# Seven-product down steps for all three tile pairs of the second layer, with GpSimd making the down factors

## The diff under test

All three pairs of the second layer go through the loop with `live` and `deferred` (NV = 3, K_V = 8). The plain `gather`, the split of `w_out_b` by ACT and DVE and their block sums are gone. GpSimd makes the seven down factors of each of the eight block pairs (`make_down`) in 18 elementwise steps with 13 DMAs of its own, in the place of `outs`: two before the first layer's third tile is copied out, two before the fourth, and four beside `k` 0 to 7. The six row blocks of the first layer's last pair are all copied out in step k = 8, before `live(8, 0)`. The last six deferred products of the last pair are done one 128-token unit after the other over all steps, not step by step over all units, and a join waits for its units alone.

```diff
-    NV = NW - 2
-    K_V = 2 * PER
+    NV = NW - 1
+    K_V = PER
...
         @block.gpsimd
...
+            def make_down(m):
+                s, nf, nh = 18 * m, 4 * m, 6 * m
...
+                load(0, down_ab, w_out_b[2 * m])
+                load(1, down_c, w_out_b[2 * m + 1][:, HALF:2 * HALF])
...
+                down_round(full_hi, down_a, s)
+                down_rest(full_lo, down_a, full_hi, s + 1)
+                keep_full(0, s + 2)
+                down_rest(down_a, down_b, down_a, s + 2)
+                pool.wait_ge(down_here[1], 16 * (m + 1))
+                down_rest(down_b, down_c, down_b, s + 3)
+                down_round(down_high, down_b, s + 4)
+                down_rest(down_b, down_b, down_high, s + 5)
+                keep_parts(6, down_b, s + 6)
+                pool.wait_ge(full_kept, 16 * (nf + 1))
...
+            for m in range(PER):
+                if m in (0, 2, 4):
+                    pool.wait_ge(stored, 16 * (2 + m // 2))
+                make_down(m)
...
         @block.tensor
...
+            def last_deferred():
+                for u in range(3):
+                    for c in range(2, PER):
+                        q = turn(NV - 1, LIVE + 1, c)
...
+                        for m, (gi, wi) in enumerate(((0, 0), (0, 1), (1, 0))):
+                            mm = pe.matmul(unit(2, u), parts[q % 8][:, gi, u * 128:(u + 1) * 128],
+                                           w_ring[q % RING][:, HALF * wi:HALF * (wi + 1)],
...
+                    mm.then_inc(last_units, 1)
...
-            for n in range(2, PER):
-                deferred(NV - 1, 1, n)
+            last_deferred()
...
             def live(k, i):
...
                     if v == 0:
-                        pe.wait_ge(rows_act, 2 * NOB)
+                        pe.wait_ge(rows_act, NOB)
...
         # copy_out(t), on ACT and on DVE
                 if t >= 1:
                     act.wait_ge(stored, 16 * t)
+                if t >= 2:
+                    act.wait_ge(full_kept, 64 * (2 * t - 2))
+                    act.wait_ge(high_kept, 96 * (2 * t - 2))
...
         # ACT in step k = K_V
                 keep_chain(k, 2)
                 if k == K_V:
-                    rows_copied(1, 3)
+                    rows_copied(0)
...
                 live_high(k, 1)
                 if k == K_V:
-                    rows_copied(1, 4)
-                    rows_copied(1, 5)
+                    for n in range(1, NOB):
+                        rows_copied(n)
...
             def join(v, n, wide, of, i):
-                dve.wait_ge(f_used, turn(v, i, PER - 1) + 1)
+                if v == NV - 1 and i == 5:
+                    dve.wait_ge(last_units, 2 if wide.start == 0 else 3)
+                else:
+                    dve.wait_ge(f_used, turn(v, i, PER - 1) + 1)
```

More of the change, by code:

```diff
@@ L79, in build @@
     NP = len(PIECES)
-    PIECES += [(1, f) for f in range(NF)]
     place = {piece: n for n, piece in enumerate(PIECES[:NP])}
@@ L165, in by_act @@
         return k > K_V
[L167 to L196, removed]
     def products(w):
@@ L260, in build @@
         total = [plain_mem[:, at:at + 3 * HALF] for at in (4608, 7424, 10624, 11392)]
[L261 to L264, removed]
+        down_a, down_b, down_c = (plain_mem[:, 10624 + HALF * n:10624 + HALF * (n + 1)] for n in range(3))
+        down_ab = plain_mem[:, 10624:11136]
+        down_full = plain_mem[:, 11392:11904]
+        down_high = plain_mem[:, 11904:12160]
+        rows_out = [plain_mem[:, at:at + 512] for at in (3072, 3584, 4096, 5760, 7424, 7936)]
         zeros = relu[:, 0, 0:128]
@@ L342, in build @@
         h_under = sem("h_under")
[L343 to L347, removed]
+        down_here = [sem(f"down_here{n}") for n in range(3)]
+        down_step = sem("down_step")
+        full_kept = sem("full_kept")
+        high_kept = sem("high_kept")
         w_here = [sem(f"w_here{n}") for n in range(RING)]
@@ L354, in build @@
         joined = sem("joined")
+        last_units = sem("last_units")
         out_stored = sem("out_stored")
@@ L680, in _ @@
                 slot(c)
-            rows = out.rearrange("(t a p) d -> t p a d", p=128, a=NOB)
             blocks = out.rearrange("(t h b p) (e n) -> t h e p b n", h=2, b=3, p=128, e=2)
[L684 to L702, removed]
             def load_down(q):
@@ L709, in load_down @@
                     sp.wait_ge(f_used, q - RING + 1)
-                else:
[L711 to L719, removed]
+                elif q < 12:
+                    sp.wait_ge(pair_down, PER - 1)
+                else:
+                    sp.wait_ge(rows_done, NOB)
+                if v == 0:
+                    sp.wait_ge(full_kept, 64 * (c + 1))
+                    sp.wait_ge(high_kept, 96 * (c + 1))
                 sp.dma_start(w_ring[q % RING].bitcast(F32), down_factors[c, i]).then_inc(w_here[q % RING], 16)
@@ L724, in next_down @@
                     load_down(q + RING)
-            def store_row(n):
-                sp.wait_ge(rows_act, NOB + n + 1)
-                sp.dma_start(rows[0, :, ROWS[n]], rows_out[ROWS[n]]).then_inc(rows_stored, 16)
             def store_total(v, n, done):
                 sp.wait_ge(joined, 7 * v + done)
-                sp.dma_start(blocks[v + 1, (0, 0, 1, 1)[n], (0, 1, 1, 0)[n]],
+                sp.dma_start(blocks[v, (0, 0, 1, 1)[n], (0, 1, 1, 0)[n]],
                              total[n].rearrange("p (b n) -> p b n", b=3)).then_inc(out_stored, 16)
@@ L737, in _ @@
                     load_factor(k, n)
+            store(NS - 1)
             for k in range(1, K_V):
[L739 to L745, removed]
                 for q in range(7):
@@ L754, in _ @@
                         load_factor(k + 2, q)
[L755 to L759, removed]
                 if 1 <= k < 3:
                     load_x2(1, k - 1)
[L762 to L772, removed]
             for k in range(K_V, NK):
                 tile, c = divmod(k - K_V, PER)
-                if 1 <= c < 3 and tile < NV - 1:
-                    load_x2(tile + 3, c - 1)
+                if 2 <= c < 4 and tile < NV - 1:
+                    load_x2(tile + 2, c - 2)
                 for n in range(7):
@@ L803, in _ @@
                         store_total(tile - 1, 1, 7)
+                if k == K_V:
+                    for e in range(NOB):
+                        keep_x2(e)
                 if c == PER - 1:
@@ L810, in _ @@
             store_total(NV - 1, 3, 5)
-            to, last = blocks[NV, 0, 1], total[1]
+            to, last = blocks[NV - 1, 0, 1], total[1]
             sp.wait_ge(joined, 7 * NV - 1)
@@ L867, in _, with down_round, down_rest, load @@
                 split_low(n)
+            def down_round(at, of, done):
+                pool.wait_ge(down_step, done)
+                pool.tensor_copy(at.bitcast(F32R), of).then_inc(down_step, 1)
+            def down_rest(at, of, high, done):
+                pool.wait_ge(down_step, done)
+                pool.tensor_tensor(at, of, high, ALU.subtract).then_inc(down_step, 1)
+            def make_down(m):
+                s, nf, nh = 18 * m, 4 * m, 6 * m
+                full_hi, full_lo = down_full[:, 0:HALF], down_full[:, HALF:2 * HALF]
+                def load(n, to, of):
+                    pool.dma_start(to, of).then_inc(down_here[n], 16)
+                def keep_full(i, done):
+                    pool.wait_ge(down_step, done)
+                    pool.dma_start(down_factors[m, i], down_full).then_inc(full_kept, 16)
+                def keep_parts(i, low, done):
+                    pool.wait_ge(down_step, done)
+                    pool.dma_start(down_factors[m, i][:, 0:HALF], down_high).then_inc(high_kept, 16)
+                    pool.dma_start(down_factors[m, i][:, HALF:2 * HALF], low).then_inc(high_kept, 16)
+                if m:
+                    pool.wait_ge(down_step, s)
+                    pool.wait_ge(high_kept, 16 * nh)
+                load(0, down_ab, w_out_b[2 * m])
+                load(1, down_c, w_out_b[2 * m + 1][:, HALF:2 * HALF])
+                pool.wait_ge(down_here[0], 16 * (m + 1))
+                if m:
+                    pool.wait_ge(full_kept, 16 * nf)
+                down_round(full_hi, down_a, s)
[8 more added lines that the diff above has]
+                pool.wait_ge(full_kept, 16 * (nf + 1))
+                down_round(full_hi, down_a, s + 6)
+                down_rest(full_lo, down_a, full_hi, s + 7)
+                keep_full(2, s + 8)
+                down_rest(down_a, down_c, down_a, s + 8)
+                pool.wait_ge(high_kept, 16 * (nh + 2))
+                load(2, down_b, w_out_b[2 * m + 1][:, 0:HALF])
+                down_round(down_high, down_c, s + 9)
+                down_rest(down_c, down_c, down_high, s + 10)
+                keep_parts(5, down_c, s + 11)
+                pool.wait_ge(full_kept, 16 * (nf + 2))
+                down_round(full_hi, down_a, s + 11)
+                down_rest(full_lo, down_a, full_hi, s + 12)
```

(214 more changed lines are left out.)

58 lines of the change are left out of this document (8 added, 50 removed).

## What the kernel has to compute

```python
# attention: 4 x 8 heads, 576 positions, head size 64, each position sees the last 64
scores = scale * np.matmul(q, k.transpose(0, 1, 3, 2))
mask = (rel >= 0) & (rel < 64)
attn = softmax(np.where(mask, scores, -1e9));  x = attn @ v      # as 2304 tokens x 512
# first layer: 512 -> 2048 -> 512
h = x @ w_in;  r = np.maximum(h, 0.0);  x = (s * (r * r) + b) @ w_out
# second layer: 512 -> 2048 -> 512
h = x @ w_in;  g = np.maximum(h, 0.0) + alpha * np.minimum(h, 0.0);  out = g @ w_out
```

## Where the time went without the edit

| what | us |
|---|---|
| time, median of 3 runs (lowest, highest) | 839.05 (838.34, 839.32) |
| the profiled execution's own time | 837.07 |
| its span in the trace | 835.1 |
| PE busy | 825.4 (99%) |
| DVE busy | 583.6 (70%) |
| ACT busy | 454.2 (54%) |
| POOL busy | 14.7 (2%) |
| share of DMA engines' time, queue q1 | 69.6% |
| granted TensorE clock | 1.00 throughout |

### Its profile

One profiled execution on the slowest core, in us unless ns is written; L12 is line 12 of the kernel. 1 busy time (PEld: TensorE's weight loads), 2 busy tenths in 40 slices (PEclk: granted clock), 3 DMA queues, 4 the chain that ended last, 5 costly groups with the idle time before them and its releaser, 6 DMA issues.

```text
span 835.1 us, 16565 instructions
## 1 busy us (share of the span) xinstructions
PE 825.4 (99%) x5894; PEld 785.7 (94%) x5894; DVE 583.6 (70%) x1388; ACT 454.2 (54%) x1072; POOL 14.7 (2%) x30
## 2 busy tenths in 40 slices
PE   8999999999999999999999999999999999999998
PEld 7999999999999999999999988888999999999998
DVE  7777677667666376666778677788666777666664
ACT  7666565565555344445446533434466676566663
POOL 6000000000000000000000000000000000000000
PEclk9999999999999999999999999999999999999999
DMA  6844358876453632687867799886999788888463
GB/s 235 271 157 147 112 207 297 285 222 243 146 184 135 215 131 75 226 284 262 288 212 253 219 317 330 281 278 226 302 387 296 250 247 264 278 273 250 142 175 128
DMA packets 110080, 192.72 MB, mean 231 GB/s; under 512 B 11056, under 2 KB 37168, under 8 KB 110000
## 3 DMA queue, kind: packets, MB, share of 16 engines
q1 hardware_dynamic: 110000, 191.68, 69.6%
HBM read 136.59 MB, written 55.05 MB: 229 GB/s over the span
## 4 chain that ended last, share of the span: by engine, by line
PE 88%; DVE 6%; ACT 2%; issue 1%; DMA 1%; SPq 1%; DVEq 0%; POOL 0%; ACTq 0%
PE hid L941 23%; PE hid L873 16%; PE acc L903 16%; PE acc L1015 6%; PE acc L1032 6%; PE acc L967 5%; PE acc L992 2%; PE bank_x L1059 2%; PE bank_x L1050 2%; PE bank_y L1015 1%; PE bank_x L1015 1%; PE bank_y L971 1%; PE bank_x L971 1%; DVE plain_mem L1919 1%; DVE plain_mem L1917 1%
## 5 line engine op out<-in xcount | busy, mean ns | idle before, releaser
L941 PE MATMUL hid<-split_mem 128*128 128x384 f32 x1302 | 252.4, 335 | 2.8 <-DVE plain_mem L1888 1.4
L941 PEld LDWEIGHTS hid<-split_mem 128*128 128x128 f32 x1302 | 222.5, 188 | 12.7 <-issue 7.5
L873 PE MATMUL hid<-split_mem 128*128 128x384 f32 (+2 forms) x780 | 147.2, 337 | 0.0
L903 PE MATMUL acc<-split_mem,w_out 128*128 128x384 f32 x768 | 145.1, 337 | 0.0
L873 PEld LDWEIGHTS hid<-split_mem 128*128 128x128 f32 x780 | 133.3, 188 | 2.5 <-issue 2.4
L903 PEld LDWEIGHTS acc<-split_mem,w_out 128*128 128x128 f32 x768 | 133.1, 188 | 1.2 <-issue 0.2
L967 PE MATMUL acc<-split_mem,w_out 128*128 128x512 f32 x192 | 68.7, 391 | 0.0
L1689 DVE SCALAR_TENSOR_TENSOR plain_mem<-plain_mem,consts 128x384 f32<-128x384 f32 x64 | 39.5, 618 | 39.8 <-ACT plain_mem L1237 39.4
L1424 ACT ACTIVATE split_mem<-plain_mem 128x384 fp32r<-128x384 f32 x64 | 33.6, 525 | 52.1 <-DVE plain_mem L1919 51.0
L1888 DVE TENSOR_TENSOR plain_mem<-hid,plain_mem 128x384 f32<-128x384 f32 x72 | 40.0, 555 | 31.0 <-ACT plain_mem L1337 15.2
L1237 ACT ACTIVATE plain_mem<-hid 128x384 f32<-128x384 f32 x64 | 31.3, 489 | 52.3 <-PE hid L873 51.3
(11 more groups left out here) (163 smaller groups left out, 1254.1 us busy)
## 6 DMA issues: line engine op xcount, KB each, us to landing
split_mem<-factors_scratch SPq DMA_DIRECT2D x224, 256.0 KB, 3.8
w_out<-down_scratch SPq DMA_DIRECT2D x112, 256.0 KB, 3.1
factors_scratch<-plain_mem SPq DMA_DIRECT2D x88, 256.0 KB, 2.7
plain_mem<-in_qk SPq DMA_DIRECT2D x15, 640.0 KB, 5.1
plain_mem<-in_v SPq DMA_DIRECT2D x18, 512.0 KB, 4.2
down_scratch<-plain_mem SPq DMA_DIRECT2D x32, 256.0 KB, 3.5
plain_mem<-in_w_in_a SPq DMA_DIRECT2D x24, 256.0 KB, 3.3
factors_scratch<-split_mem SPq DMA_DIRECT2D x24, 256.0 KB, 3.4
```

The source lines that it names most:

```text
L873: mm = pe.matmul(hid[f % 2][:, at], w_in[:, f, wi, dc, :], x[t % 2][:, xi, dc, at], start=(dc == 0 and n == 0), stop=(dc == ND - 1 and n = ...
L903: mm = pe.matmul(acc[dc][:, 0:TILE], w_out[:, wi, f, dc * 128:(dc + 1) * 128], g[:, f % 2, gi, :], start=(f == 0 and n == 0), stop=(f == N ...
L941: mm = pe.matmul(product_bank(k, n)[:, 0:TILE], ring[k % 2][:, n, wi, cc * 128:(cc + 1) * 128], xc[n][:, xi, cc * TILE:(cc + 1) * TILE], s ...
```

## Timing with the edit

The edit saved 1.2% of the run time.

| | before | changed |
|---|---|---|
| time, median (lowest, highest), us | 838.69 (838.13, 839.32) | 828.87 (827.34, 830.57) |
| span of the profiled execution, us | 835.1 | 825.5 |

The ratio of the times is 0.9883 (95% interval 0.9867 to 0.9898): the change saves 9.8 us.

A forecast was written before the change was run, and what follows sets the result against it. The prediction took TensorE to bound the second layer. Its terms, 839.05 - 11.8 + 3 (hand-over) - 0.6 (end) + 1 (GpSimd friction), gave about 830.5 us, with 826.5 to 836.5 holding it 8 times in 10.

The forecast's parts named there:

- A plain pair turns into a seven-product pair, 11.8 us less.: Second layer's first pair: its period of 130.60 us becomes one of 118.80, with TensorE bounding, saving 11.8 us.
- The plain pair's 2.8 us of idle belong to the step between the layers, which remains; 3 us come back.: Step from first to second layer: 2.8 us idle stays, five row copies precede the first live product; 3 us charged.
- DVE's load is lower and does not bind.: Second layer's first pair: DVE busy 85.06 against 102.48 us, DMA share stays 0.88; neither expected to bind.
- GpSimd's work costs 1 us of friction.: GpSimd's new down factors: perhaps 30 us per block pair, two having about 80 us before the copy-out; 1 us charged.
- DMA round trips and the copy-outs that wait for them: First layer: DMA round trips in a block pair's chain could make copy-outs stall TensorE by over 10 us each.
- 0.4 and 0.7 us: GpSimd's steps: estimated times of a rounding and a subtraction of 256 columns; 18 steps take some 10 us.
- the 30 estimated: GpSimd's block pair: 18 elementwise steps plus 13 DMAs and their waits, perhaps 30 us.
- the feared 850 us: Strongest opposing case: a block pair takes 50 us or more, time ends near 850 us; slower overall had chance 0.10.
- At the end only the narrow join follows the last matmul: 0.6 us.: Kernel's end: the 512-column join (0.69 us) need no longer follow the last matmul, only the 256-column one; saves 0.6 us.

## Review

### Why the prediction was right, and where its terms were off

The kernel became 9.8 us faster (838.69 to 828.87); the prediction said 830.5 us from 839.05, 8.5 us less. The main cause is as forecast: the first pair of tiles of the second layer stopped being the slow one. From its first down matmul to the next pair's first it took 130.7 us before and 119.1 after, which is 11.6 us; the other stretches of the profiled executions add up to a loss of 2 us.

**"A plain pair turns into a seven-product pair, 11.8 us less."** Right, and 11.6 measured. But it is two gains. At 231.5, 174 and 120 ns for matmuls of 512, 384 and 256 columns, TensorE's own work fell from 125.1 to 118.9 us: 6.2 us. The other 5.4 are waits of TensorE that disappeared, because the block sums of the down weights (the work of DVE and ACT on them, and their stores) are no longer made beside that pair. With only those sums left out of the kernel before, and the plain steps kept, the pair took 125.3 us without a wait and the kernel 832.18 instead of 838.03. With 5.6 us of matmuls left out and the sums kept, the kernel gained only 2.05 us and TensorE's booked waits in the pair doubled, from 2.6 to 5.5 us. So taking the sums away pays by itself, and fewer columns pay in full only where the sums have left. Which part of the sums' work held TensorE was not parted: the longest booked wait, 1.0 us, goes back to a store that ACT waited for.

**"The plain pair's 2.8 us of idle belong to the step between the layers, which remains; 3 us come back."** This step failed. The waits lay inside the plain steps and came from the work on the block sums. The six row copies before the first seven-product down matmul cost next to nothing: that matmul starts right behind the up matmuls, the stretch that ends with it took 125.1 us with GpSimd's work left out against 125.0 before, and the pair behind it took 119.1 us, the next one 119.3. The term should have been zero. The trace of before had the sign of it: in the first 48 us after the hand-over TensorE was busy 47.85, in the next 72 only 69.33 (47.6 and 67.7 by the price of its matmuls), so the idle was not at the hand-over.

**"DVE's load is lower and does not bind."** Right for the pair; that the vector work and its stores had held TensorE up before was not seen.

**"GpSimd's work costs 1 us of friction."** The mechanism was looked for in the wrong place (DMA round trips and the copy-outs that wait for them), and the size was too small. The changed kernel without GpSimd's work took 825.43 us, so it costs 3.4, or 2.8 if each is taken against the kernel before beside it. With its DMAs alone the kernel took 825.19, with its elementwise steps alone 829.82: it is the steps. They lengthen those DVE operations that read both inputs from SBUF: in the first layer's last pair the subtraction of 384 columns took 745 ns instead of 554 and that of 256 columns 589 instead of 419. DVE was busy 108.3 us there instead of 91.9, and the stretch grew from 125.0 to 126.5 us (128.3 with the steps alone). The single steps were taken too short as well, 0.4 and 0.7 us against 0.52 and 0.82 in the mean. The copy-outs never waited long enough to matter: one block pair took about 27 us, near the 30 estimated, and TensorE was busy 78.89 of the 79 us from 178 to 257 us and all of the next 88. So the feared 850 us were far off.

**"At the end only the narrow join follows the last matmul: 0.6 us."** Right in kind. The tail after TensorE's end shrank from 3.7 to 2.6 us, since the wide join's own store leaves early too; with the old order put back the tail was 3.8 us. That kernel took 829.94 us, 1.1 more, but its runs overlap with the changed kernel's.

The sum came out so near by luck, because the errors were opposed: 3 us too much held back at the hand-over and 0.5 too little at the end, against 2.4 us too little for GpSimd. (The terms as written add up to 830.65, put as about 830.5.) What stays open: the 1.0 us before the last first-layer pair, and the 0.7 us of the second pair. That last first-layer pair starts at 347.8 to 348.7 us in the three traces with GpSimd's elementwise steps and at 346.8 to 347.2 in four of the five without them, which points to GpSimd, but in the fifth it starts at 348.2.

### What to carry to other kernels

When an engine is 98% busy in a stretch, work out its own work from the price of single instructions: here 125.1 of 130.7 us, and the missing 5.6 were nearly half of what the stretch had to give. Ask next which work beside it makes those gaps. Here taking that work away paid 5.85 us by itself, while 5.6 us less of the busiest engine's own work paid 2.05, so plan both cuts together. Idle GpSimd time is not free: the block sums that moved there had been 22.7 us of DVE's and 9.7 us of ACT's time in the stretch that those held up, and GpSimd's steps charged about 3 us elsewhere, a good trade because DVE had slack where the work went.

### What the runs showed of the hardware

DVE's elementwise steps take longer in the mean while GpSimd's run, and which DVE operation suffers depends on where its inputs are. With both in SBUF the subtraction of 384 columns went from 554 to 745 ns in the mean; with one in PSUM it stayed at 551 to 555 ns over 49 instructions. GpSimd's own subtraction of 256 columns took 721 ns at the least, 752 in the median and 819 in the mean, and up to 1331. So they vary as well, but no run has them beside an idle DVE, and what DVE costs GpSimd is not shown. The Trainium skill (SBUF — State Buffer, Who interferes with whom) says that a DVE instruction with two SBUF inputs contends with a GpSimd instruction that reads SBUF, as its second input comes through the shared read interface. By that rule the subtraction with both inputs in SBUF should slow and the one with an input in PSUM should not, and the trace agrees.

The 104 DMAs issued from GpSimd's own queue, 13 for each block pair, cost no time that can be seen beside a DVE that was busy some 90 of 125 us: 825.19 us with them alone and 825.43 without them.

A matmul's price in this fp32r kernel is not quite proportional to its columns: 120 ns for 256, 174 for 384, 231.5 for 512, all at a granted clock of 1.00, the level of 2.4 GHz.
